# Attention output computed transposed: v stationary, masked scores moving, two heads in the column halves of the array

### What is the reference?

```python
scores = scale * np.matmul(q, k.transpose(0, 1, 3, 2))
Dmat = np.where(rel >= 0, gamma[:, None, None] ** rel[None, :, :], 0.0)
attn = np.matmul(scores * Dmat[None], v)                 # (8, 8, 576, 64)
x = attn.transpose(0, 2, 1, 3).reshape(4608, 512)
logits = x @ w_gate + modality_bias[modality_id]         # argmax: the token's expert
x = gate_w[:, None] * (np.maximum(x @ w1[e], 0) @ w2[e]) # expert e's tokens
h = np.maximum(x @ w_in, 0); out = (h * h) @ w_out
```

### What was edited?

The output product swaps its operands. Before, the masked scores of a head were the weights, its zero-padded `v_z` block moved past them, and the result had tokens in the partitions. Now the 64 columns of v of one head are the weights, the masked scores move, and the two heads of a pair write partitions 0 to 63 and 64 to 127 of the transposed output. The product with the state swaps likewise. ScalarE evicts the transposed output straight into `xt_a`, which the gate logits read; TensorE then transposes it back, and ScalarE copies that into `x_row` for the scatter, one tile later than before. `v_z`, its zero fill and GpSimd's two copies a tile are gone; TensorE waits for v's load instead. The gate logits stand before the output product in the last tile of a pair too. The state update is as it was.

```diff
@@ -208,7 +208,6 @@
         qkv = [at(f"qkv{r}", 6 * r, [P, 3, DIM]) for r in range(RING)]
         q_s = [at(f"q_s{r}", 18 + 2 * r, [P, DIM]) for r in range(RING)]
         k_s = [at(f"k_s{r}", 24 + 2 * r, [P, DIM]) for r in range(RING)]
-        v_z = [at(f"v_z{r}", 30 + 4 * r, [P, HP, 2, P]) for r in range(RING)]
         q_t = [at(f"q_t{r}", 42 + 2 * r, [P, HP, P]) for r in range(RING)]
         k_t = [at(f"k_t{r}", 48 + 2 * r, [P, HP, P]) for r in range(RING)]
         scores_sb = at("scores_sb", 54, [P, 2, HP, P])
@@ -268,7 +267,7 @@
         decay_loaded = sem("decay_loaded")
 
         q_loaded, k_loaded, v_loaded = ([sem(f"{a}_loaded{r}") for r in range(RING)] for a in "qkv")
-        q_scaled, k_scaled, v_placed = sem("q_scaled"), sem("k_scaled"), sem("v_placed")
+        q_scaled, k_scaled = sem("q_scaled"), sem("k_scaled")
         qk_transposed, q_t_ready, k_t_ready = sem("qk_transposed"), sem("q_t_ready"), sem("k_t_ready")
         scores_done, scores_masked = sem("scores_done"), sem("scores_masked")
         state_done, state_ready = sem("state_done"), sem("state_ready")
@@ -278,7 +277,7 @@
         exp_done = sem("exp_done")
         rank_done = sem("rank_done")
         scattered = [sem(f"scattered{r}") for r in range(RING)]
-        v_begun, scatters_begun, y_begun, w_begun = sem("v_begun"), sem("scatters_begun"), sem("y_begun"), sem("w_begun")
+        scatters_begun, y_begun, w_begun = sem("scatters_begun"), sem("y_begun"), sem("w_begun")
         first_known = sem("first_known")
         first_loaded = sem("first_loaded")
         first_h, first_l = sem("first_h"), sem("first_l")
@@ -316,7 +315,7 @@
         ROUTE = ROUTE_A + ROUTE_B
         DMAS = [2 if n == SEAM else 1 for n in range(PAIR)]
         DMAS_PAIR = [sum(DMAS[r::RING]) for r in range(RING)]
-        POOL_SETUP, SETUP, ZEROED = 8, 12, 2 * RING + 2
+        POOL_SETUP, SETUP, ZEROED = 8, 12, RING + 2
         TABLE_FRONT, TABLE_STEPS = 18, 29
 
         def loaded(g, n):
@@ -503,18 +502,12 @@
                     pool.wait_ge(k_loaded[r], loaded(g, n))
                     if first and n == 0:
                         pool.wait_ge(decay_loaded, 16)
-                        pool.wait_ge(zeroed, RING)
                     if not (first and n < RING):
                         pool.wait_ge(o_done, t - RING + 1)
                     pool.tensor_tensor(
                         k_s[r][:].rearrange("p (h d) -> p h d", h=HEADS),
                         qkv[r][:, 1, :].rearrange("p (h d) -> p h d", h=HEADS),
                         decay_sb[:, n, 1, :].unsqueeze(2).broadcast_to([P, HEADS, HD]), ALU.mult).then_inc(k_scaled, 1)
-                    pool.wait_ge(v_loaded[r], loaded(g, n))
-                    pool.sem_inc(v_begun, 1)
-                    v_of = qkv[r][:, 2, :].rearrange("p (m w d) -> p m w d", m=HP, w=2)
-                    pool.tensor_copy(v_z[r][:, :, 0, 0:HD], v_of[:, :, 0, :])
-                    pool.tensor_copy(v_z[r][:, :, 1, HD:P], v_of[:, :, 1, :]).then_inc(v_placed, 1)
                     if not (first and n < 3):
                         scatter(t - 3, n - 3)
                     if first and n > 0:
@@ -584,30 +577,31 @@
 
                     if first and n == 0:
                         q_k_t(0, 0)
-                    if not (first and n == 0):
-                        x_t_copy(t - 1)
+                    if n > 0:
+                        x_rows(g, n - 1)
+                    elif not first:
+                        x_rows(g - 1, PAIR - 1)
                     if n < PAIR - 1:
                         q_k_t(n + 1, t + 1)
                     else:
                         next_pair(act, g, lambda g1: q_k_t(0, PAIR * g1))
                     first_weights(act, g, n, first_piece_high)
-                    if not (first and n == 0) and n < PAIR - 1:
+                    if not (first and n == 0):
                         softmax_sum(t - 1)
 
                     act.wait_ge(o_done, t + 1)
-                    if not (first and n < RING):
-                        act.wait_ge(scattered[r], 16 * (PAIR // RING * g + n // RING))
-                    act.activation(x_row[r][:, 0:DIM], ps_o[:], ACT.Copy).then_inc(x_ready, 1)
-                    if n == PAIR - 1:
-                        softmax_sum(t - 1)
+                    act.activation(xt_a[:].rearrange("p m i -> p (m i)"), ps_o[:], ACT.Copy).then_inc(xt_ready, 1)
 
             def first_piece_high(g, i):
                 act.wait_ge(first_loaded, 16 * KF * (g - 1))
                 act.activation(w_h[:, bass.ds(i, 1), :], w_raw[:, bass.ds(i, 1), :], ACT.Copy).then_inc(first_h, 1)
 
-            def x_t_copy(t):
+            def x_rows(g, n):
+                r, t = n % RING, PAIR * g + n
                 act.wait_ge(x_transposed, t + 1)
-                act.activation(xt_a[:].rearrange("p m i -> p (m i)"), ps_xt[:], ACT.Copy).then_inc(xt_ready, 1)
+                if not (isinstance(g, int) and g == 0 and n < RING):
+                    act.wait_ge(scattered[r], 16 * (PAIR // RING * g + n // RING))
+                act.activation(x_row[r][:, 0:DIM], ps_xt[:], ACT.Copy).then_inc(x_ready, 1)
 
             def softmax_sum(t):
                 act.wait_ge(route_step, ROUTE * t + 3)
@@ -617,7 +611,7 @@
                                accum_out=sum_all[:, bass.ds(t, 1)]).then_inc(exp_done, 1)
 
             pairs(act, pair_body)
-            x_t_copy(TILES - 1)
+            x_rows(PAIRS - 1, PAIR - 1)
             softmax_sum(TILES - 1)
 
 
@@ -741,8 +735,6 @@
                     decay_sb[:, n, 0, :].unsqueeze(2).broadcast_to([P, HEADS, HD]), ALU.mult).then_inc(q_scaled, 1)
 
 
-            for r in range(RING):
-                dve.memset(v_z[r][:], 0.0).then_inc(zeroed, 1)
             for r in range(RING):
                 dve.memset(x_row[r][:, DIM:ROW], 0.0).then_inc(zeroed, 1)
             scale_q(0, 0, 0)
@@ -1110,12 +1102,12 @@
                                  start=True, stop=True)
                 ins.then_inc(scores_done, 1)
 
-            def transpose_x(t, r):
-                pe.wait_ge(x_ready, t + 1)
+            def transpose_x(t):
+                pe.wait_ge(xt_ready, t + 1)
                 if not (isinstance(t, int) and t == 0):
-                    pe.wait_ge(xt_ready, t)
+                    pe.wait_ge(x_ready, t)
                 for m in range(KD):
-                    ins = nc.tensor.transpose(ps_xt[:, m * P:(m + 1) * P], x_row[r][:, m * P:(m + 1) * P], ident[:])
+                    ins = nc.tensor.transpose(ps_xt[:, m * P:(m + 1) * P], xt_a[:, m, :], ident[:])
                 ins.then_inc(x_transposed, 1)
 
             def ranks(t):
@@ -1154,19 +1146,21 @@
             def outputs(g, n, t):
                 r = n % RING
                 pe.wait_ge(scores_masked, 2 * t + 2)
-                pe.wait_ge(v_placed, t + 1)
+                pe.wait_ge(v_loaded[r], loaded(g, n))
                 if not (isinstance(t, int) and t == 0):
-                    pe.wait_ge(x_ready, t)
+                    pe.wait_ge(xt_ready, t)
                 for m in range(HP):
                     for w in range(2):
-                        ins = mm(ps_o[:, m * P:(m + 1) * P], scores_sb[:, w, m, :], v_z[r][:, m, w, :],
-                                 start=(m == 0 and w == 0), stop=True)
+                        half = slice(w * HD, (w + 1) * HD)
+                        head = slice(m * P + w * HD, m * P + (w + 1) * HD)
+                        ins = mm(ps_o[half, m * P:(m + 1) * P], qkv[r][:, 2, head], scores_sb[:, w, m, :],
+                                 start=(m == 0), stop=True)
                 if n > 0:
 
                     rows = EDGE if n == SEAM else P
                     pe.wait_ge(state_ready, 2 * ((PAIR - 1) * g + n))
                     for m in range(HP):
-                        ins = mm(ps_o[0:rows, m * P:(m + 1) * P], q_t[r][:, m, 0:rows], state_sb[:, m, :],
+                        ins = mm(ps_o[:, m * P:m * P + rows], state_sb[:, m, :], q_t[r][:, m, 0:rows],
                                  start=False, stop=True)
                 ins.then_inc(o_done, 1)
 
@@ -1181,7 +1175,7 @@
                         nc.tensor.transpose(ps_route[:, 3 * P:3 * P + TILES], mod_rows[:], ident[0:TILES, 0:TILES])\
                           .then_inc(mod_transposed, 1)
                     if not (first and n == 0):
-                        transpose_x(t - 1, (n - 1) % RING)
+                        transpose_x(t - 1)
                     if n < PAIR - 1:
                         transpose_qk(n + 1, t + 1)
                     else:
@@ -1191,14 +1185,12 @@
                     if n < PAIR - 1:
                         add_state(g, n)
 
-                    if not (first and n == 0) and n < PAIR - 1:
+                    if not (first and n == 0):
                         gate_logits(t - 1)
                     outputs(g, n, t)
-                    if n == PAIR - 1:
-                        gate_logits(t - 1)
 
             pairs(pe, pair_body)
```

(2 more changed lines are left out.)

### What did one profiled run look like?

How to read it: one execution, slowest core, us unless ns; L and a number is a source line. 1 busy time by engine, 2 the same in 40 slices (tenths; PEclk the granted TensorE clock), 3 DMA queues, 4 the chain that set the end, 5 groups by cost and what they waited for, 6 DMA issues and landing times.

```text
span 1562.8 us, 25618 instructions
## 1 busy us (share of the span) xinstructions
PE 1526.9 (98%) x8277; PEld 1294.6 (83%) x8278; DVE 635.0 (41%) x1366; ACT 427.5 (27%) x772; POOL 154.3 (10%) x206
## 2 busy tenths in 40 slices
PE   7998989899999999999999999999999999999999
PEld 7998989788888888888788888888888888888887
DVE  6887878552223423222443232232323223232322
ACT  2333434242111312111343222222222222232322
POOL 4433333110000000000000000000000000000000
PEclk9999999999999999999999999999999999999999
DMA  6776755362111111111321001010101001010000
GB/s 133 167 174 150 175 128 135 132 233 96 46 42 41 41 47 41 47 41 61 112 92 55 1 2 52 0 54 0 54 0 49 5 0 54 0 54 0 27 0 27
DMA packets 151286, 100.20 MB, mean 64 GB/s; under 512 B 117085, under 2 KB 125441, under 8 KB 151233
## 3 DMA queue, kind: packets, MB, share of 16 engines
q1 hardware_dynamic: 142416, 71.77, 17.7%
q0 software_dynamic: 7952, 27.68, 4.8%
q10 hardware_dynamic: 864, 0.14, 0.1%
HBM read 68.71 MB, written 30.85 MB: 64 GB/s over the span
## 4 chain that ended last, share of the span: by engine, by line
PE 91%; DMA 3%; issue 2%; DVE 2%; SPq 1%; ACT 0%; DVEq 0%; POOLq 0%; ACTq 0%
PE bank L1083 85%; PE bank L1247 2%; DMA qkv<-in_q 2%; PE bank L1096 1%; PE bank L1218 1%; PE bank L1296 1%; PE bank L1118 1%; SPq L341 1%; DVE scores_sb L843 0%; DVE first L804 0%; DMA y_in<-y_rows 0%; DMA x_sorted<-x_row,place_i 0%; DMA y_rows<-y_sb,meta 0%; DMA x_in<-x_sorted 0%; SPq L369 0%
## 5 line engine op out<-in xcount | busy, mean ns | idle before, releaser
L1083 PE MATMUL bank<-x2t_h,w2nd 128*128 128x512 f32 x1152 | 376.7, 389 | 1.2 <-DVE x2t_l L1044 1.2
L1083 PE MATMUL bank<-w2nd,sq_h 128*128 128x512 f32 x1152 | 357.3, 391 | 0.0
L1051 DVE TENSOR_TENSOR sq<-relu 128x512 f32<-128x512 f32 x144 | 99.6, 692 | 519.2 <-ACT relu L700 519.2
L1083 PEld LDWEIGHTS bank<-x2t_h,w2nd 128*128 128x128 f32 x1152 | 216.2, 188 | 46.4 <-issue 1.4
L1083 PEld LDWEIGHTS bank<-w2nd,sq_h 128*128 128x128 f32 x1152 | 214.3, 188 | 46.2 <-issue 2.5
L700 ACT ACTIVATE relu<-bank 128x512 f32<-128x512 f32 x144 | 86.2, 599 | 551.5 <-PE bank L1083 551.5
L1083 PE MATMUL bank<-w2nd,sq_l 128*128 128x512 f32 x576 | 224.5, 390 | 0.0
L1083 PE MATMUL bank<-x2t_l,w2nd 128*128 128x512 f32 x576 | 224.1, 389 | 0.0
L1083 PEld LDWEIGHTS bank<-w2nd,sq_l 128*128 128x128 f32 x576 | 108.2, 188 | 22.8
L1083 PEld LDWEIGHTS bank<-x2t_l,w2nd 128*128 128x128 f32 x576 | 108.1, 188 | 22.3
L1083 PE MATMUL bank<-w_h,xt_h 128*128 128x512 f32 x296 | 119.8, 405 | 2.2 <-DVE xt_l L892 2.1
(11 more groups left out here) (156 smaller groups left out, 1815.3 us busy)
## 6 DMA issues: line engine op xcount, KB each, us to landing
x_in<-x_sorted SPq DMA_DIRECT2D x37, 260.0 KB, 2.6
y_in<-y_rows SPq DMA_DIRECT2D x36, 256.0 KB, 3.6
out<-out_sb SPq DMA_DIRECT2D x36, 256.0 KB, 2.1
qkv<-in_k SPq DMA_DIRECT2D x32, 256.0 KB, 3.2
qkv<-in_q SPq DMA_DIRECT2D x32, 256.0 KB, 3.9
qkv<-in_v SPq DMA_DIRECT2D x32, 256.0 KB, 4.3
w_raw<-in_moe_w POOLq DMA_DIRECT2D x4, 2048.0 KB, 12.0
w_raw<-in_moe_w SPq DMA_DIRECT2D x16, 256.0 KB
```

The costliest lines, as they stand in the source:

```text
L1051: dve.tensor_tensor(sq[:, c % 2, :], relu2[:, c % 2, :], relu2[:, c % 2, :], ALU.mult).then_inc(sq_ready, 1)
L1083: return nc.tensor.matmul(*args, skip_group_check=True, **kw)
```

### How long did it take before?

| what | value |
|---|---|
| time, median of 3 runs | 1569.92 us (1568.52 to 1570.03) |
| span of the profiled execution | 1562.8 us |
| TensorE busy over the span | 1526.9 us (98%) |
| VectorE busy | 635.0 us (41%) |
| ScalarE busy | 427.5 us (27%) |
| GpSimd busy | 154.3 us (10%) |
| mean granted TensorE clock | 0.993 |
| between 110 and 140 us: TensorE / VectorE / ScalarE / GpSimd busy | 29.75 / 25.52 / 10.69 / 12.45 us |
| between 110 and 140 us: DMA share | 0.76 |

### What was predicted before the run?

TensorE was taken to pace attention's undisturbed tiles, with VectorE nearly as full. Of the full 36 x 0.8 = 29 us, 5 + 13 = 18 us were expected to arrive, for 1552 us, range 1543 to 1565.

### What happened to the run time?

New time over old: 0.9881, so faster.

| | before | after |
|---|---|---|
| time, median | 1569.22 us (1565.85 to 1570.03, 4 runs) | 1549.33 us (1546.64 to 1551.76, 4 runs) |
| ratio, with its 95% interval | | 0.9881 (0.9862 to 0.9900) |
| the same pair again, on another occasion | 1565.68 us (13 runs) | 1552.81 us (5 runs), ratio 0.9917 (0.9886 to 0.9949) |
| span of the profiled execution | 1562.8 us | 1550.1 us (its own time 1551.76 us) |
| first score product to last, attention | 10.15 to 278.73 us | 10.29 to 266.99 us |

The kernel is faster by about 1 per cent; the two comparisons together say 13 to 20 us. The profiled execution of before is one of its quick ones, so the two spans are only 12.7 us apart.

What follows compares the result with a forecast made beforehand.

Steps and rivals of the forecast that it cites:

- a cap on the gain that was put down to VectorE: Attention tiles: VectorE, nearly as full as TensorE, lets only 5 + 13 = 18 us of the full 29 us arrive.
- If the column halves overlap as the row halves do, each tile loses about 0.8 us of TensorE time.: Attention's v product: its 16 instructions' weight loads fall from 1.87 us towards the scores' 0.97; full gain 36 x 0.8 = 29 us.
- VectorE's own cycle is about 6.95 us in the 16 tiles that also split a weight piece; there 0.3 us a tile, in the other 20 about 0.65.: Attention tiles: 7.57 us between mask ends hold 0.62 us of waiting; expected gains 5 us and 13 us.
- GpSimd loses its two v copies, which nobody waits for.: Attention tiles: GpSimd's two v copies go away, and no gain was counted since nobody waits for them.
- The stalls at pair boundaries stay.: Attention, between pairs of tiles: the stalls there were expected to remain, with no gain counted.
- The path to the gate logits.: From attention output to gate logits: one transpose and one copy fewer, mattering only at the very end, under 1 us.

### Why was the prediction right, and in which step it was off?

The forecast was 1552 us with a range of 1543 to 1565, and faster. The measurement is 1549.33 us, a ratio of 0.9881 (0.9862 to 0.9900), and in a second comparison 1552.81 against 1565.68 us. The total was right, and in part by luck: the cost of changing the array's shape was left out, a cap on the gain that was put down to VectorE stood in for it, and some 3 us from shorter intervals at pair boundaries, which were not forecast, stood against 3.5 us lost ahead of the seams.

**The main cause.** The v product is TensorE time in a stage that TensorE paces, and the column halves cut its block, from its first weight load to that of the next block, from 1.78 to 1.02 us a tile. With the halves undone, so that v sat zero-padded in full-width weights again (with its zero fill and GpSimd's two copies a tile) while the transposed result, its eviction and the order of the gate logits stayed as changed, the kernel took 1565.37 us against 1567.56 before (0.9987), and the tile 7.19 us as before. The rest of the change is worth about 2 us. The copies are not the main part: with the halves kept and only the copies put back the kernel took 1555.32 us against 1565.68 before (0.9928). Between these two kernels, which both make the copies, lie 0.0059 of the time, some 9 us.

**"If the column halves overlap as the row halves do, each tile loses about 0.8 us of TensorE time."** The size was right for the block (1.78 - 1.02 = 0.76 us), the reason was half of it. With the four products of one half issued first and then the four of the other, so that neighbours no longer alternate, the block took 1.51 us, the tile 7.10 us and the kernel 1558.12 us against 1565.68 before. Of the 0.76 us, 0.27 comes with the narrower weights alone, and that is net of the 0.17 us at the block's end; 0.49 comes from neighbours in different halves. The Trainium skill's page "TensorE: Matmul & The Clock Gate", section "LDWEIGHTS (loading the stationary operand)", has the load's time in proportion to the columns and independent of the rows. The trace of that kernel agrees on the rows (128 columns took 187 ns with 64 rows and 191 with 128). On the columns it agrees in direction only: 64 of them took 136 ns, not half of 191.

**The step that was left out: entering and leaving the column halves.** The prediction took the block's saving as the tile's. The undisturbed tile (scores to scores, away from pair boundaries and seams) fell from 7.19 to 6.80 us only, 0.39 for the block's 0.76. The way in costs 0.19 us: the gate logits' block, eight instructions as before, went from 0.90 to 1.09 us. The way out costs the 0.17 us that every state product after it waited, already inside the 1.02. With the v product cut in two visits to the column halves, the same 24 instructions took 0.35 us more and the tile 6.96 us instead of 6.80 to 6.82. The Trainium skill, "TensorEngine Tiling (Array Packing)", section "Key Properties", says that a change of tiling mode drains TensorE; these two gaps agree with it. Of the 0.76 us, 0.19 went here; 0.1 to 0.2 more went into waits of TensorE for VectorE and into the state update's block, now 1.00 us where it was 0.89.

The price could be read in the trace of before, since there the seam's product with the state has 64-column weights:

```profile
254.05 1.87 PEld L1083 LDWEIGHTS bank<-v_z,scores_sb 128*128 128x128 f32 x16
...
256.04 0.85 PEld L1083 LDWEIGHTS bank<-state_sb,q_t 128*64 128x64 f32 x8
```

The v block ahead of it took 1.99 us (254.05 to 256.04) instead of 1.78, and the scores behind it, at 257.05, carry a gap of 0.17 us: 0.21 on the way in and 0.17 on the way out. The prediction passed over that gap as not worth naming.

**"VectorE's own cycle is about 6.95 us in the 16 tiles that also split a weight piece; there 0.3 us a tile, in the other 20 about 0.65."** In the profile the median tile with a split fell by 0.33 us, 7.19 to 6.86, and the one without by 0.40, 7.18 to 6.78. The second number was too high, for the missing term holds in all tiles alike. The first came out by luck, since VectorE's cycle was taken too long. The reading was off: the two masks end at 259.67 and 267.32, so 7.65 us apart and not 7.57, which less the 0.62 of waiting for q gives 7.03, and 6.87 less a further wait of 0.16 us for TensorE. And the cycle did not stay: between two masks of a tile with a split it now has 6.90 us with 0.46 of waiting for q, so 6.44 of its own. What shrank is a product of the routing, 128x8 elements, that was stretched to 1.37 us and now takes 0.83.

**"GpSimd loses its two v copies, which nobody waits for."** By the trace VectorE did: in 26 of 36 tiles before, that same product ended less than 0.08 us behind the end of GpSimd's scaling of k or of a v copy (in one tile at 264.73, the first copy at 264.70), and where it did not its median was 0.22 us. While TensorE paced the tile this cost nothing that shows. With the column halves it does: with the two copies put back, into a buffer that no product reads, the product's median went from 1.02 to 1.55 us, the tile from 6.82 to 7.06 us, and TensorE waited 22 times for VectorE's routing step instead of 11. In the time it made 2.5 us, which is within the noise. So the copies had to go for the column halves to bring their full gain in the tile.

**"The stalls at pair boundaries stay."** They stayed, with 7.9 us of VectorE's unexplained waits ahead of the masks, against 8.8 before, but not whole: the seven boundary intervals got 5.8 us shorter, about twice the 0.39 us a tile that was due to them. That comes without the column halves too: in the kernel with the halves undone they were 5.7 us shorter. Why is open. Not foreseen either was the loss ahead of the seams. In the tile ahead of the third and of the fourth seam VectorE waits for the seam's q, and through VectorE and ScalarE so does TensorE; at the fourth the wait grew from 1.58 to 2.27 us, the granted clock fell for the next stretch, and the interval took 10.4 us instead of 8.7, where an ordinary interval got 0.4 us shorter. In a second profile of the changed kernel one of the two intervals shows this (10.32 us) and the other does not (8.16), so it differs from one execution to the next.

**The path to the gate logits.** The forecast of under 1 us at the end of the stage holds: from the last scores to the first expert product it is 13.1 us (266.99 to 280.13), against 13.85 (278.73 to 292.58).

In sum, in the profiled executions, attention's first to last score product is 11.9 us shorter: 20 undisturbed tiles give 6.6, the four seams' own tiles 3.0, the boundaries 5.8, and the intervals ahead of the seams take back 3.5. Against the kernel with the halves undone it is 12.1 us shorter, and of these the undisturbed tiles give 10.6, the seams' own tiles 2.3 and the boundaries 0.1, while the intervals ahead of the seams take back 0.9.

### What carries over to other kernels?

Look at an f32 product of 128x128 blocks that are half zeros as a candidate for array halves: as weights of 64 columns it ran at 84 ns an instruction instead of 111, and at 53 with neighbours in different halves, so the order of the loop is worth as much as the shape. Count the visits to another array shape and not only the instructions in it, at about 0.35 us a visit in and out here, and keep products of one shape together. Look for such a price in the trace you already have. Then look at what stands second, since here half of the block's saving was gone by the end of the tile, into those visits and into waits for an engine that had 0.6 us to spare. And before you call an engine's work free because no semaphore hangs on it, look whether another engine's instructions end when it ends.

### What did the runs show of the hardware?

- Two column halves overlap in f32 with the same rows in both: 16 loads of 64 columns took 0.85 us with neighbours in different halves and 1.34 us with neighbours in the same half, with nothing else changed. One load took about as long in both (141 and 136 ns); it is the spacing that fell. The Trainium skill, "TensorE: Matmul & The Clock Gate", section "The mechanism", has weight loads overlap running matmuls only where the row group differs; here the row group is the same, and the measurement decides.
- A change of the array's shape between full width and column halves cost 0.19 to 0.21 us on the way in and 0.17 us on the way out, in the kernel before (at the seam) as in the changed one.
- One of VectorE's instructions, a product of 128x8 elements, had a median of 0.22 us where it did not end with GpSimd's scaling or copies. It took 1.37 us in a tile of the kernel before, where it ended 0.03 us behind the end of a GpSimd copy, and with GpSimd's two copies put into the changed kernel its median rose from 1.02 to 1.55 us.
- A wait of 2.27 us was followed by a lower clock. After it the granted clock was 0.64 over 4 us, which is part of that stretch at 1.2 GHz and the rest at 2.4, and eight weight loads took 1.83 us instead of 0.97. After the wait of 1.58 us in the kernel before it stayed at 1.00. The length of one wait does not settle it: in the kernel with the halves undone, the clock stayed at 1.00 over the 6 us from the ends of waits of 2.56 and 2.43 us, and fell after one of 2.38.
